# Gram and query products of a delta-rule recurrence joined to products of 128 columns, in four parts a chunk

### What is the reference?

```python
def _attn_ref(q, k, v, beta):          # 4 batches, 8 heads, 768 steps, head_dim 48
    k_n = k / (np.linalg.norm(k, axis=-1, keepdims=True) + 1e-06)
    state = np.zeros((B, H, D, D)); y = np.zeros_like(q)
    for t in range(S):
        kt, vt, bt = k_n[:, :, t], v[:, :, t], beta[:, :, t, None]
        y[:, :, t] = einsum('bhd,bhde->bhe', q[:, :, t], state)
        v_old = einsum('bhde,bhd->bhe', state, kt)
        state = state + bt[:, :, :, None] * einsum('bhd,bhe->bhde', kt, vt - v_old)
    return y

def reference(**kwargs):
    x = attn_out.transpose(0, 2, 1, 3).reshape(B * S, H * D)    # 3072 tokens of 384
    x = _moe_ref(x, ...)     # 8 experts, each token to the one of its largest logit
    return _moe2_ref(x, ...) # 4 experts, every token through all, weighted by shares
```

### What does the change do?

For chunks 4 to 11, the Gram product (keys by keys) and the query product (keys by queries) of a head, which have the same stationary keys, become one product of 128 columns: `kq_sb` holds keys and queries of a head such that both are read in one operand. Its result takes 128 columns of a bank, so 4 heads fill one, and the 16 heads are done in 4 parts that alternate between banks 0 and 1. Two parts stand where the two halves of the Gram product stood; the other two stand before and after the right product of level 16, which is no longer interleaved with query heads. ScalarE scales the Gram half of each part, VectorE masks the query half after it. Chunks 0 to 3 keep the two separate products.

```diff
+        NPART = 4
+        PART = NPAIR // NPART
+
+        def parts_done(n, j=NPART):
+            return 8 + NPART * (n - 4) + j if n >= 4 else 2 * n + 2
+
+        def part_bank(j):
+            return bank[j % 2][:].rearrange("q (h w i) -> q h w i", w=2, i=CH)
...
             def blocks_written(n, first, last):
-                sp.wait_ge(r_ok, 2 * n + 2)
+                sp.wait_ge(r_ok, parts_done(n))
...
+            def keys_product(n, j):
+                if n >= NC:
+                    return
+                pe.wait_ge(k_in[n % NKQ], loads_of(n))
+                pe.wait_ge(q_in[n % NKQ], loads_of(n))
+                pe.wait_ge(r_ok, parts_done(n, j - 1))
+                pe.wait_ge(pt_ok, parts_done(n, j - 1))
+                for h in part_heads(j):
+                    for a in HALVES:
+                        last = mul(part_bank(j)[half_rows(a), h % PART], keys(n, a, 0, h), kq_sb[half_rows(CH - a), n % NKQ, :, h])
+                last.then_inc(r_mm, 1)
...
             for c in range(1, NC):
                 predict0(c)
                 gates_turned(c - 1)
-                gram0(c)
+                keys_product(c + 3, 0)
                 solve0_with_predict1(c)
-                gram1(c)
+                keys_product(c + 3, 1)
...
                 left16(c)
                 gates_product(c - 1)
-                query0(c)
-                query1_with_right16(c)
+                keys_product(c + 3, 2)
+                right16(c)
+                keys_product(c + 3, 3)
                 delta1(c)
...
# ScalarE
+            def part_scaled(n, j):
+                if n >= NC:
+                    return
+                act.wait_ge(gain_ok, n + 1)
+                act.wait_ge(r_mm, parts_done(n, j + 1))
+                for h in part_heads(j):
+                    last = act.activation(R[:, n % NR, h, :], part_bank(j)[:, h % PART, 0], ACT.Copy, scale=minus_gain[:, n, h:h + 1])
+                last.then_inc(r_ok, 1)
...
-                if c + 3 < NC:
-                    gram_scaled(c + 3, 0)
-                    gram_scaled(c + 3, 1)
+                part_scaled(c + 3, 0)
+                part_scaled(c + 3, 1)
...
+                part_scaled(c + 3, 2)
                 x_taken(c, 0)
+                part_scaled(c + 3, 3)
...
# VectorE
+            def part_masked(n, j):
+                if n >= NC:
+                    return
+                dve.wait_ge(r_ok, parts_done(n, j + 1))
+                dve.tensor_tensor(part_of(PT[:, n % NPT], j).rearrange("q (g o) i -> q g o i", o=2),
+                                  bank[j % 2][:].rearrange("q (g o w i) -> q g o w i", o=2, w=2, i=CH)[:, :, :, 1],
+                                  strict_half.rearrange("q (o i) -> q o i", o=2).unsqueeze(1).to_broadcast([128, PART // 2, 2, CH]), ALU.mult)                   .then_inc(pt_ok, 1)
...
                 if c >= 2:
                     expert_chosen(c - 2)
+                part_masked(c + 3, 0)
                 if c + 2 < NC:
                     for i in range(1, 6):
                         substitute(c + 2, i)
                 delta_taken(c, 0)
                 if c >= 1:
                     error_taken(c, 1)
+                part_masked(c + 3, 1)
...
+                if c + 4 < NC:
+                    squares_summed(c + 4)
+                part_masked(c + 3, 2)
                 if c + 1 < NC:
                     level16_taken(c + 1)
-                if c + 4 < NC:
-                    squares_summed(c + 4)
-                if c + 3 < NC:
-                    query_masked(c + 3, 0)
-                    query_masked(c + 3, 1)
+                part_masked(c + 3, 3)
```

More of the change, by code:

```diff
@@ L382, in fused_kernel, with part_heads, part_of @@
         IN_SP = 5
+        NPART = 4
+        PART = NPAIR // NPART
+        def parts_done(n, j=NPART):
+            return 8 + NPART * (n - 4) + j if n >= 4 else 2 * n + 2
+        def part_heads(j):
+            return range(PART * j, PART * j + PART)
+        def part_of(tile, j):
+            return tile[:, PART * j:PART * j + PART]
+        def part_bank(j):
+            return bank[j % 2][:].rearrange("q (h w i) -> q h w i", w=2, i=CH)
         def gram_bank(n, p):
             first = ((0, 3), (4, 5), (0, 3), (4, 5))
-            return bank[first[n][p]] if n < 4 else bank[p]
+            return bank[first[n][p]]
         def query_bank(n, p):
@@ L892, in gram_ready @@
                 pe.wait_ge(k_in[n % NKQ], loads_of(n))
[L893 to L896, removed]
+                if n >= 2:
                     pe.wait_ge(r_ok, 2 * n - 2)
@@ L912, in query_ready @@
                 pe.wait_ge(q_in[n % NKQ], loads_of(n))
-                if n >= 4:
-                    pe.wait_ge(r_ok, 2 * n + p + 1)
-                elif n == 3:
+                if n == 3:
                     pe.wait_ge(pt_ok, 5 + p)
@@ L1042, in delta_ready @@
             def delta_ready(c, p):
-                pe.wait_ge(pt_ok, 2 * c + p + 1)
+                pe.wait_ge(pt_ok, parts_done(c, 2 * p + 2) if c >= 4 else 2 * c + p + 1)
                 pe.wait_ge(delta_ok, 2 * c + p + 1)
@@ L1049, in delta_ready @@
                     pe.wait_ge(state_read, 2 * c + p - 1)
[L1051 to L1057, removed]
             def solve0(c):
@@ L1069, in solve1 @@
                 a.then_inc(f_mm, 1)
[L1071 to L1077, removed]
             def advance0(c):
@@ L1101, in left16 @@
                 a.then_inc(z16_mm, 1)
[L1103 to L1109, removed]
             def delta0(c):
@@ L1137, in left32 @@
                 a.then_inc(z32_mm, 1)
[L1139 to L1145, removed]
             def right32(c):
@@ L1205, in delta0_with_state1 @@
                     b.then_inc(state_read, 1)
-            def query1_with_right16(c):
-                if c + 3 < NC:
[L1209 to L1212, removed]
-                    if c + 3 < NC:
[L1214 to L1220, removed]
             def gates_turned(c):
@@ L1288, in _ @@
             delta1(0)
-            query0(0)
+            query_product(3, 0)
             left32(0)
-            query1(0)
+            query_product(3, 1)
             right32(0)
@@ L1310, in _ @@
                 if c + 3 >= NC:
-                    pe.wait_ge(r_ok, 2 * NC)
-                    pe.wait_ge(pt_ok, 2 * NC)
+                    pe.wait_ge(r_ok, parts_done(NC - 1))
+                    pe.wait_ge(pt_ok, parts_done(NC - 1))
                     keep_warm(2, 0)
@@ L1565, in level16_rows @@
             def level16_rows(n):
-                act.wait_ge(r_ok, 2 * n + 2)
+                act.wait_ge(r_ok, parts_done(n))
                 if n >= 1:
```

### What does the profiler show before the change?

How to read it: one execution, slowest core, us unless ns; L and a number is a source line. 1 busy time by engine, 2 the same in 40 slices (tenths; PEclk the granted TensorE clock), 3 DMA queues, 4 the chain that set the end, 5 groups by cost and what they waited for, 6 DMA issues and landing times.

```text
span 1380.5 us, 34219 instructions
## 1 busy us (share of the span) xinstructions
PE 1306.2 (95%) x12713; PEld 1192.2 (86%) x12714; DVE 1002.0 (73%) x1866; ACT 347.4 (25%) x849; POOL 407.3 (30%) x564
## 2 busy tenths in 40 slices
PE   6788888789999999989999999999999999999996
PEld 6777887778998989878999999999999999999996
DVE  5778787466656666688787777777777777777775
ACT  4557665421111011141112111112111112111110
POOL 2113231152633344663211213131212213131325
PEclk8999999899999999999999999999999999999998
DMA  8756554452323330100000000000000000000003
GB/s 187 148 118 149 131 135 112 137 173 87 119 106 115 115 110 25 41 13 12 13 23 11 23 12 23 12 23 11 11 23 11 23 11 23 11 23 11 12 23 114
DMA packets 101967, 85.55 MB, mean 62 GB/s; under 512 B 57520, under 2 KB 93488, under 8 KB 101872
## 3 DMA queue, kind: packets, MB, share of 16 engines
q1 hardware_dynamic: 77520, 44.57, 13.2%
q10 hardware_dynamic: 21280, 29.94, 7.0%
q0 software_dynamic: 3072, 9.71, 1.9%
HBM read 68.01 MB, written 16.18 MB: 61 GB/s over the span
## 4 chain that ended last, share of the span: by engine, by line
PE 87%; DVE 5%; issue 3%; DMA 1%; POOL 1%; ACT 1%; ACTq 0%; POOLq 0%; DVEq 0%; SPq 0%
PE bank L1329 24%; PE bank L1331 24%; PE bank L1330 24%; PE bank L869 10%; PE bank L1365 2%; PE bank L1032 1%; POOL out_dram L863 1%; PE bank L1038 1%; PE bank L1336 1%; DVE sums L2255 1%; PE bank L1226 1%; DVE Y L1914 0%; DVE x_mixed L2242 0%; DVE X L1917 0%; DMA gram_blocks<-R 0%
## 5 line engine op out<-in xcount | busy, mean ns | idle before, releaser
L2270 DVE SCALAR_TENSOR_TENSOR y_all<-bank,aux_all,y_all 128x384 f32<-128x384 f32 x360 | 217.9, 615 | 102.6 <-PE bank L1331 100.4
L2255 DVE TENSOR_TENSOR sums<-bank,sums 128x512 f32<-128x512 f32 x336 | 223.6, 688 | 58.9 <-PE bank L1331 45.8
L1778 ACT ACTIVATE gTh<-sums 128x512 fp32r<-128x512 f32 x192 | 110.9, 625 | 614.4 <-PE bank L1331 610.6
L1329 PE MATMUL bank<-v2h,gTh 128*128 128x384 f32 x768 | 257.4, 335 | 1.4 <-DVE y_all L2270 0.7
L1331 PE MATMUL bank<-v2h,gTl 128*128 128x384 f32 x768 | 257.3, 335 | 0.0
L1330 PE MATMUL bank<-v2l,gTh 128*128 128x384 f32 x768 | 257.0, 335 | 0.0
L701 POOL TENSOR_TENSOR w_split_sb<-w_raw,w_split_sb 128x384 fp32r<-128x384 f32 (+1 forms) x98 | 110.3, 1170 | 155.3 <-ACT w_split_sb L1732 143.5
L1329 PEld LDWEIGHTS bank<-v2h,gTh 128*128 128x128 f32 x768 | 144.2, 188 | 3.9 <-DVE y_all L2270 1.0
L1330 PEld LDWEIGHTS bank<-v2l,gTh 128*128 128x128 f32 x768 | 144.2, 188 | 1.8
L1331 PEld LDWEIGHTS bank<-v2h,gTl 128*128 128x128 f32 x768 | 144.2, 188 | 0.0
L2259 DVE SCALAR_TENSOR_TENSOR gTl<-sums,gTh 128x512 fp32r<-128x512 f32 x192 | 139.6, 768 | 4.7 <-ACT gTh L1778 1.5
(11 more groups left out here) (248 smaller groups left out, 2612.6 us busy)
## 6 DMA issues: line engine op xcount, KB each, us to landing
w_raw<-in_moe_w_dram ACTq DMA_DIRECT2D x13, 1536.0 KB, 6.9
xs_in<-x_rows SPq DMA_DIRECT2D x31, 203.0 KB, 2.4
v_raw<-in_moe_w_dram SPq DMA_DIRECT2D x15, 384.0 KB, 3.1
kq_sb<-in_kq_dram SPq DMA_DIRECT2D x28, 192.0 KB, 4.0
vt_sb<-in_vt_dram ACTq DMA_DIRECT2D x20, 192.0 KB
vA_raw<-in_moe_w_dram SPq DMA_DIRECT2D x15, 256.0 KB, 2.6
kq_sb<-in_kq_dram SPq DMA_DIRECT2D x14, 256.0 KB, 4.8
x_rows<-zeros SPq DMA_DIRECT2D x15, 203.0 KB, 3.3
```

The lines of the kernel that those rows point to most:

```text
L1329: pe.matmul(dst, lh, rh, start=first, stop=False)
L1778: act.activation(sum_place(gTh, k), sums[:, SUM_TILE[k]], ACT.Relu).then_inc(g_hi, 1)
L2255: dve.tensor_tensor(out_, x, y, ALU.add).then_inc(sum_ok, 1)
L2270: dve.scalar_tensor_tensor(out=a, in0=src, scalar=share, in1=a, op0=ALU.mult, op1=ALU.add).then_inc(acc_ok, 1)
```

### How long did it take before?

| | |
|---|---|
| time, median of 3 runs | 1385.28 us (1379.84 to 1386.29) |
| profiled execution, its own time | 1382.3 us |
| its span | 1380.5 us |
| granted TensorE clock, mean | 0.985 |
| PE busy | 1306.2 us (95%) |
| PEld busy | 1192.2 us (86%) |
| DVE busy | 1002.0 us (73%) |
| POOL busy | 407.3 us (30%) |
| ACT busy | 347.4 us (25%) |
| first and last masking of `PT` | starts at 19.1 and 219.5 us |
| first and last product of `delta` and `PT` (all chunks) | 54.7 and 273.9 us |

### What was predicted before the run?

The Gram blocks' trip through DRAM was to bind: the period grows from 19.5 to 26.5 us, some is won back, so 6 us in each of 8 chunks, 48 us in all: 1433 us, range 1404 to 1452.

### Did it help?

New time over old: 1.0454, so slower.

The changed kernel takes 1445.9 us (median of 4 runs, 1444.6 to 1448.9) against 1384.0 us before (median of 4 runs, one more than in the table above), a ratio of 1.0454 with a 95% interval of 1.0423 to 1.0485: 62 us more.

What follows compares the result with a forecast made beforehand.

Steps and rivals of the forecast that it cites:

- the wait that the forecast named: Recurrence: VectorE's substitution waits for gram, whose trip through DRAM starts only when R is complete; 26.5 us a period against 19.5.
- R is complete 8.6 us later and the writes wait for all of R: ScalarE's scaling: R complete at about 200.9 instead of 192.33, and SyncE's block writes leave only after all of it.
- gram has half a microsecond of slack, so its trip sets the new loop of 26.5 us: Gram's DRAM trip: 12.6 us from R to gram, 13.8 from substitution to R complete, plus 0.4 mask, less 0.3.
- The loop of gram: Recurrence: R's block writes, gram's load through DRAM, VectorE's substitution, then R complete again; claimed 26.5 us a period.
- gram and Y: Two trips through SyncE's queue: the Gram blocks with a loop of 26.5 us, Y's blocks with a similar one of 25 us.
- the forecast mechanism: Late R delays the Gram blocks' DRAM trip into VectorE's substitution; 6 us for each of 8 chunks, 48 us in all.
- some of the 7 us will be won back, 6 us a chunk are left: Recurrence period: transfers less crowded in a longer chunk win some back; 6 us for each of 8 chunks, 48 us.
- TensorE saves 0.3 us a chunk: TensorE's row of products: joining halves instructions but columns stay, and the right product stops sharing the array; 0.3 us a chunk.
- the opposite case: Transfers shrink into the slack and TensorE's row binds; halved instructions save 1 us a chunk, 8 us: 1377 us; faster 0.06.

Runs made afterwards that it cites:

- best placed version: Changed kernel with loads ahead of block writes, all four parts early, part 3 directly behind part 2, VectorE's first-level sum ahead of squares and last two masks: 1384.24 us.

### Why was the prediction right in outcome and wrong in the wait it named?

**Outcome.** Forecast: 1433 us in a range of 1404 to 1452, slower with a chance of 0.90. Measured: 1445.9 us. The direction and the range held; the 62 us are 14 more than the 48 forecast. That the number came so near is in part luck: the wait that the forecast named gives 1413 us where it binds alone, and a second one, which it did not name, gives the rest.

**The main cause.** The second half of the scaled Gram matrix R now comes late in each chunk, and SyncE's queue, which holds the writes of its blocks, holds three of the four loads of the next chunk's keys and queries behind them. TensorE takes up the next chunk's joined product in order and waits for those loads once a chunk, 6.7 to 7.6 us in the four chunks between 100 and 210 us; each time it starts within 0.2 us of the landing of the last query load. With the loads alone moved ahead of the writes the time fell from 1445.9 to 1413.4 us. With the two late parts of the products alone moved early it fell to 1414.8 us, with both to 1385.7 us, where the kernel before has 1384. A single wait that makes the writes late in the kernel before, products untouched, costs 32 us (1416.3 us). Some 15 us of the 62, by which the changed kernel stays above that one when only a key load stands behind the writes in both (1430.9 us), no run takes apart.

**The step "R is complete 8.6 us later and the writes wait for all of R".** Right: 7.6 us. Before, the writes began 7.1 us ahead of VectorE's sum of the first level, now 0.55 us behind it.

**The step "gram has half a microsecond of slack, so its trip sets the new loop of 26.5 us".** This is the step that failed. The loop of gram was real, but a longer one stood beside it in the same queue. Gram's load was issued at 201.32 and took 5.8 us, to 207.1, and VectorE began the substitution only at 211.37, behind its mask, which waited for the first joined product: gram was 4 us early. The forecast followed only two customers of the queue, gram and Y, and not the key and query loads between them, though the trace of before showed them there, and though the change itself makes the first product of a chunk need the queries, which had half a chunk more before. Their loop is 7.4 us from the start of the writes to the issue of the last query load, 6.3 us to the first joined product, and 15.2 us from there to R complete, 28.9 us. With the loads out of the way gram's loop does bind: 1413.4 us, periods of 21 to 26 us, and VectorE waits for gram. So the forecast mechanism is worth about 29 us and the one it missed another 32.

**The step "some of the 7 us will be won back, 6 us a chunk are left".** Right in sign for gram's loop and too small. Where that loop binds, with the loads ahead, the period is 23.4 us against 19.4 before, so 4 us a chunk are left. In the changed kernel the way from the writes to the landing of gram took 12.8 us (12.6 in the sum), but from the start of the substitution to R complete it was 11.9 us (211.37 to 223.22) and not 13.8. The 62 us, 7.7 us in each of 8 chunks, come from the other loop.

**The clock, left out of the sum.** The wait lets TensorE's clock fall. Windows of the changed kernel: us, PE, PEld, DVE, ACT, POOL busy, then the granted clock:

```profile
196.00:201.00 5.00, 4.44 (x134) 4.09 (x134) 3.17 (x11) 3.90 (x14) 1.61 (x7) 1.00 0.37 36
201.00:208.00 7.00, 0.01 (x1) 0.04 (x2) 0.43 (x4) 2.38 (x8) 0.81 (x3) 0.76 0.97 219
208.00:212.00 4.00, 4.00 (x90) 4.00 (x92) 0.87 (x5) 0.93 (x4) 0.00 (x0) 0.56 0.21 52
```

After seven idle microseconds the granted clock is 0.56, near the lower of the two levels (1.2 of 2.4 GHz), for the next four. The two early parts with the solve between them took 4.46 us (207.99 to 212.45) at that clock and 2.83 us (188.19 to 191.02) at a clock of 1.00, in the version with all four parts early and the loads ahead, so 1.6 us a chunk of TensorE time, of which the part up to ScalarE's scaling lies on the loop. The Trainium skill, "TensorE: Matmul & The Clock Gate", section "What's actually happening", has the two levels and says that the array is throttled by default and that activity releases it; this trace agrees.

**The step "TensorE saves 0.3 us a chunk".** Too small. In the best placed version each joined product was cut into its two again: 1384.2 us joined against 1391.6 us cut, 7.4 us or 0.9 us in each of 8 chunks, which is the size that the forecast had given to the opposite case. Yet no version with joined products was faster than the kernel before: the best is level with it (1384.2 against 1384.8 us), so the four parts and the order of the loads still cost about what joining gives. Where, stays open.

### What carries over to other kernels?

When a change makes a result complete later, look up every queue that waits for it and list all that stands behind the wait, not only what carries that result; here the key and query loads cost 32 us and the Gram blocks themselves 29. Loads that depend on nothing of the chunk belong ahead of writes that wait for its results, once those are late: 32 us here. It is not free: the same move in the kernel before, where the writes were on time, lost 5 us, and why is open. Fusing two products also fuses what they wait for: the joined product needs keys and queries at the time at which one of them used to be enough.

### What did the runs show that was not expected?

- Joined products save time though the array streams as many columns. At full clock 16 instructions of 128 columns take about 0.85 us and 32 of 64 columns about 0.82 us when they run alone, so no saving was due; yet in the best placed version the whole kernel gains 7.4 us by the joining. In one profile of each, TensorE's idle time named "issue" between 85 and 250 us is 12.9 us joined (6.0 + 3.5 + 3.4) and 20.3 us cut (9.6 + 8.9 + 1.0 + 0.8); the cut form's profile is of a slow one among its executions, 1395.6 us where the median is 1391.6, so the difference is rather large in it. Two lines of the cut form:

```profile
PE bank L880 <- issue: 9.6, 12, 1.7
PE bank L1057 <- issue: 8.9, 5, 3.7
```

- These gaps, up to 3.7 us long, stand in the middle of rows of products that wait for no semaphore, and the page counts 63 transfers of the queue named "instruction" joined against 67 cut. Instruction fetch could explain both, but no run took it apart, and it stays open.
- The Trainium skill, "Runtime: NRT & Kernel Launch", section "Instruction fetch mechanics", says that the sequencer streams a long program by itself and that the cost at a block's end is mostly hidden. If these gaps are fetches, this kernel doesn't agree: they take 8% to 12% of the stretch; no run here shows that they are.
- Products on different quarters of the array (64*64 of it each) overlap without being interleaved in the program. The joined products read one half of the partitions and write the other; the right product stays in its half, so the two use different quarters. In the changed kernel, which gave up the interleaving of query heads and right product, the right product's first instructions start at 220.25 us, while the last of the third joined part, which stand ahead of them in the program, start up to 220.57 us (TensorE's timeline, 220 to 226 us):

```profile
220.25 0.27 PE L883 MATMUL bank<-Y,Z 64*64 64x64 f32 x2
220.35 0.28 PE L883 MATMUL bank<-kq_sb 64*64 64x128 f32 x2
220.36 0.28 PE L883 MATMUL bank<-Y,Z 64*64 64x64 f32 x4
220.46 0.28 PE L883 MATMUL bank<-kq_sb 64*64 64x128 f32 x2
...
220.57 0.28 PE L883 MATMUL bank<-kq_sb 64*64 64x128 f32 x2
```
